# A parametric two-matrix stage behind attention and experts: spelled-out order of work, precomputed sums of the second matrix, other engines for some sums and slopes

## The diff under test

The sums of the second matrix's blocks are no longer made by GpSimd in the last group: VectorE makes them during the first four experts, two chunks at a time, they are stored to DRAM (`sums_o`) and loaded with the matrix. From the second group on, GpSimd makes the four sums of y's blocks that VectorE made. In the first pass the order on ScalarE, VectorE and in the store queue is spelled out per chunk and differs from the one before; so are the last group and the first steps of the second pass, where the pieces of the second matrix are put one by one between the other work. Of the last group's slopes one half of the hidden width is now done in the first pass, the other remains late. TensorE's program is unchanged. Cut to its core:

```diff
+        sums_o = nc.dram_tensor("sums_o", (NP, P, 4, DM // 2), F32).ap()
...
+        blocks_o = late_w[2].rearrange("p (a i d) -> p a i d", a=2, i=4)
...
+                for i, (h, d) in enumerate(((0, 1), (1, 0), (1, 1), (0, 0))):
+                    sp.dma_start(blocks_o[:, :, i, :], WO[:, h, bass.ds(2 * k, 2), d * DM // 2:(d + 1) * DM // 2])\
+                      .then_inc(raw_loaded, 16)
...
+                sp.dma_start(sums_o[bass.ds(2 * k, 2)].rearrange("a p i d -> p a (i d)"),
+                             blocks_o.rearrange("p a i d -> p a (i d)")).then_inc(sums_stored, 16)
+                wait_apart(sp, sums_stored, 80 * k + 80)
...
+                if c < 2:
+                    sp.wait_ge(w_lo_ready, E * CH + 1)
+                else:
+                    sp.wait_ge(wo_lo_ready, 4 * (c - 2) + 4)
                 sp.dma_start(raw_o[c % 2][:], WO[:, :, c, :]).then_inc(raw_o_loaded[c % 2], 16)
+                if c < 2:
+                    sp.wait_ge(w_lo_ready, E * CH + 2)
+                sp.dma_start(sum_o[c % 2][:], sums_o[c]).then_inc(raw_o_loaded[c % 2], 16)
...
-            def sums_out(c):
-
-                raw, sums = raw_o[c % 2], sum_o[c % 2]
-                b11, b12, b21, b22 = raw[:, 0, 0:DM // 2], raw[:, 0, DM // 2:DM], raw[:, 1, 0:DM // 2], raw[:, 1, DM // 2:DM]
-                pool.wait_ge(raw_o_loaded[c % 2], 16 * (c // 2 + 1))
-                if c >= 2:
-                    pool.wait_ge(wo_lo_ready, 4 * c - 4)
-                pool.tensor_tensor(sums[:, 3, :], b12, b11, ALU.subtract).then_inc(sum_o_made, 1)
-                pool.tensor_tensor(sums[:, 0, :], b22, b12, ALU.subtract).then_inc(sum_o_made, 1)
-                pool.wait_ge(sum_o_made, 4 * c + 1)
-                pool.tensor_tensor(sums[:, 2, :], b22, sums[:, 3, :], ALU.subtract).then_inc(sum_o_made, 1)
-                pool.wait_ge(sum_o_made, 4 * c + 3)
-                pool.tensor_tensor(sums[:, 1, :], b21, sums[:, 2, :], ALU.subtract).then_inc(sum_o_made, 1)
...
+            def sum_y(g, i):
+
+                wait_apart(pool, yT_ready, 2 * g + 2)
+                if i in (1, 3):
+                    wait_apart(pool, t_ready, 4 * g + (1 if i == 1 else 2))
+                a, b = ((b12, b11), (b22, tT[:, 0]), (b22, b12), (b21, tT[:, 1]))[i]
+                pool.tensor_tensor(tT[:, i], a, b, ALU.subtract).then_inc(t_ready, 1)
+
+            with pool.Fori(1, B) as g:
+                for i in range(4):
+                    sum_y(g, i)
...
             def group(g):
+                if begun:
+                    high(g, P4)
+                copy_first(g, 0, P1)
+                if begun:
+                    high(g, P5)
+                    high(g, P7)
+                copy_first(g, 0, P6)
+                if begun:
+                    rectify(g - 1, NP - 2, 1)
+                    rectify(g - 1, NP - 1, 0)
+                copy_first(g, 0, P7)
+                copy_first(g, 1, P1)
+                if begun:
+                    rectify(g - 1, NP - 1, 1)
+                copy_first(g, 1, P6)
+                rectify(g, 0, 0)
+                copy_first(g, 1, P7)
+                copy_first(g, 2, P1)
+                copy_first(g, 2, P6)
+                rectify(g, 0, 1)
+                rectify(g, 1, 0)
+                copy_first(g, 2, P7)
+                copy_first(g, 3, P1)
+                rectify(g, 2, 0)
+                copy_first(g, 3, P6)
+                rectify(g, 1, 1)
+                copy_first(g, 3, P7)
+                copy_first(g, 4, P1)
+                rectify(g, 2, 1)
...
+                copy_first(g, 6, P7)
+                rectify(g, 6, 0)
+                copy_first(g, 7, P1)
+                high(g + 1, P1)
+                high(g + 1, P2)
+                copy_first(g, 7, P6)
+                high(g + 1, P3)
+                high(g + 1, P6)
+                copy_first(g, 7, P7)
...
+            def rectify_out(s, j, t0):
+
                 act.wait_ge(g_loaded[j], 32 * B + (256 if s >= 4 * B else 0))
                 if s > 4 * (B - 1):
-                    act.wait_ge(sloped, f0 - 8)
-                act.activation(neg_o[h][:, :, t0:], gq[j][h][:, :, t0:], ACT.Relu, scale=-1.0).then_inc(rectified_o, 1)
-                act.activation(gq[j][h][:, :, t0:], gq[j][h][:, :, t0:], ACT.Relu).then_inc(rectified_o, 1)
+                    act.wait_ge(sloped, 4 * (s - 4 * (B - 1)))
+                act.activation(neg_o[:, :, t0:], gq[j][1][:, :, t0:], ACT.Relu, scale=-1.0).then_inc(rectified_o, 1)
...
+            out_high(0, 0)
+            out_high(0, 1)
+            copy_first(B - 1, 0, P7)
+            copy_first(B - 1, 1, P1)
+            out_high(0, 2)
+            copy_first(B - 1, 1, P6)
+            out_high(0, 3)
+            rectify(B - 2, NP - 1, 1)
...
+                        dve.tensor_tensor(b11_o, b12_o, b11_o, ALU.subtract).then_inc(s1_made, 1)
+                        dve.wait_ge(s2_made, 2 * e + 1)
                         dve.tensor_tensor(sum_w[:, 3], raw_w[:, 1], sum_w[:, 1], ALU.subtract).then_inc(sums_made, 1)
+                        dve.wait_ge(s1_made, 2 * e + 2)
+                        dve.tensor_tensor(b12_o, b22_o, b12_o, ALU.subtract)
+                        dve.tensor_tensor(b22_o, b22_o, b11_o, ALU.subtract).then_inc(s2_made, 1)
+                        dve.wait_ge(s2_made, 2 * e + 2)
+                        dve.tensor_tensor(b21_o, b21_o, b22_o, ALU.subtract).then_inc(sums_made, 1)
...
+            def group(g):
                 begun = not (isinstance(g, int) and g == 0)
+                if begun:
+                    low(g, P7)
+                    second_half(g - 1, NP - 1)
+                first_quarter(g, 0)
+                fourth_sum(g, 0)
+                second_quarter(g, 0)
+                if begun:
+                    slope(g - 1, NP - 2, 1)
+                    slope(g - 1, NP - 1, 0)
+                second_half(g, 0)
+                first_quarter(g, 1)
+                if begun:
+                    slope(g - 1, NP - 1, 1)
+                fourth_sum(g, 1)
+                second_quarter(g, 1)
+                second_half(g, 1)
+                first_quarter(g, 2)
+                slope(g, 0, 0)
+                turn_y(g + 1, 0, 9)
+                turn_y(g + 1, 9, 17)
+                fourth_sum(g, 2)
+                second_quarter(g, 2)
+                slope(g, 1, 0)
+                second_half(g, 2)
+                first_quarter(g, 3)
+                slope(g, 0, 1)
+                fourth_sum(g, 3)
+                second_quarter(g, 3)
+                slope(g, 2, 0)
+                slope(g, 1, 1)
+                first_quarter(g, 4)
...
+                second_half(g, 6)
+                slope(g, 6, 0)
+                low(g + 1, P1)
+                low(g + 1, P2)
+                first_quarter(g, 7)
+                low(g + 1, P3)
+                fourth_sum(g, 7)
+                second_quarter(g, 7)
+                low(g + 1, P6)
+                low(g + 1, P4)
+                low(g + 1, P5)
...
+            def slope_out(s, j, t0):
+
+                dve.wait_ge(rectified_o, 2 * (s - 4 * (B - 1)) + 2)
                 for k in range(4):
+                    f = NP + 4 * (j % 2) + k
...
...
+            out_low(0, 0)
+            second_half(B - 1, 0)
+            first_quarter(B - 1, 1)
+            slope(B - 2, NP - 1, 0)
+            out_low(0, 1)
+            fourth_sum(B - 1, 1)
+            out_low(0, 2)
+            second_quarter(B - 1, 1)
...
```

More of the change, by code:

```diff
@@ L255, in build @@
         u2_o = at("u2_o", last_at + 8 * HALF, [P, 2 * P])
-        neg_o = [at(f"neg_o{i}", quarter + (1 + i) * 2 * HALF, [P, 4, 2 * P]) for i in range(2)]
+        neg_o = at("neg_o", quarter + 2 * HALF, [P, 4, 2 * P])
         orow = [at(f"orow_{i}", a, [P, 2, DM]) for i, a in enumerate((quarter, spare_lo + 2 * HALF))]
@@ L350, in build @@
         rectified, acts_made = [[sem(f"{n}{h}") for h in range(2)] for n in ("rectified", "acts_made")]
-        raw_o_loaded, sum_o_made = [sem(f"raw_o_loaded{i}") for i in range(2)], sem("sum_o_made")
+        raw_o_loaded = [sem(f"raw_o_loaded{i}") for i in range(2)]
         wo_hi_ready, wo_lo_ready = sem("wo_hi_ready"), sem("wo_lo_ready")
@@ L630, in _ @@
             load_y(1, range(QB))
-            for c in range(NP - 2):
-                store_acts(0, c)
+            store_acts(0, 0, 0)
+            store_acts(0, 1, 0)
+            store_acts(0, 0, 1)
+            store_acts(0, 2, 0)
+            store_acts(0, 1, 1)
+            store_acts(0, 2, 1)
+            store_acts(0, 3, 0)
+            store_acts(0, 3, 1)
+            store_acts(0, 4, 0)
+            store_acts(0, 4, 1)
+            store_acts(0, 5, 0)
+            store_acts(0, 5, 1)
+            store_acts(0, 6, 0)
             with sp.Fori(1, B - 1) as g:
@@ L635, in _ @@
                 load_y(g + 1, range(QB))
[L636 to L639, removed]
+                store_acts(g - 1, NP - 2, 1)
+                store_acts(g - 1, NP - 1, 0)
```

(304 more changed lines are left out.)

243 lines of the change are left out of this document (54 added, 189 removed).

## What the kernel has to compute

```python
B, H, S, Ns, D = 8, 8, 512, 32, 64          # attention
for e in range(8):                          # experts: w1 (512,1024), w2 (1024,512)
    mask = expert_idx == e
    h = np.maximum(x[mask] @ w1[e], 0.0)
    out[mask] = gate_w[mask, None] * (h @ w2[e])
# last stage: x (4608,512), w_in (512,2048), w_out (2048,512), alpha (2048)
h = x @ w_in
g = np.maximum(h, 0.0) + alpha * np.minimum(h, 0.0)
return (g @ w_out).astype(np.float32)
```

## Baseline

| | us |
|---|---|
| time, median of 3 runs (lowest, highest) | 1415.76 (1415.29, 1415.88) |
| the profiled execution's own time | 1417.38 |
| its span | 1415.6 |
| TensorE busy in the span | 1316.4 (93%) |
| VectorE, ScalarE, GpSimd busy in the span | 903.6, 684.2, 389.3 |
| from 770 to 980 us (first pass), of 210: TensorE, VectorE, ScalarE busy | 184.6, 149.7, 126.3 |
| one sum of y's blocks on VectorE (L1601 to L1608), mean | 0.72 |
| one sum of the first matrix's blocks on VectorE (L1571 to L1576), mean | 0.69 |

### Profiler output for the unedited kernel

How to read it: one execution, slowest core, us unless ns; L and a number is a source line. 1 busy time by engine, 2 the same in 40 slices (tenths; PEclk the granted TensorE clock), 3 DMA queues, 4 the chain that set the end, 5 groups by cost and what they waited for, 6 DMA issues and landing times.

```text
span 1415.6 us, 26910 instructions
## 1 busy us (share of the span) xinstructions
PE 1316.4 (93%) x9044; PEld 1196.4 (85%) x9045; DVE 903.6 (64%) x1397; ACT 684.2 (48%) x1226; POOL 389.3 (28%) x396
## 2 busy tenths in 40 slices
PE   8999899999899999997988988998969999999978
PEld 7888688888788888877977987888969999999878
DVE  7899742234645253475776776777777676767765
ACT  6887521123423232253665665665644454544553
POOL 3563111112211112121000000000165656565443
PEclk9999999999999999998999999999989999999999
DMA  7884541125575162432333424342456444344241
GB/s 269 287 279 156 180 162 44 37 75 193 171 239 184 67 220 76 156 91 64 111 112 102 126 92 120 110 124 109 132 178 194 146 121 133 119 148 131 91 89 31
DMA packets 148204, 193.52 MB, mean 137 GB/s; under 512 B 25536, under 2 KB 98240, under 8 KB 147648
## 3 DMA queue, kind: packets, MB, share of 16 engines
q1 hardware_dynamic: 140896, 172.41, 38.4%
q0 software_dynamic: 6112, 19.93, 4.2%
q10 hardware_dynamic: 1152, 0.66, 0.2%
HBM read 125.07 MB, written 67.37 MB: 136 GB/s over the span
## 4 chain that ended last, share of the span: by engine, by line
PE 62%; DVE 15%; issue 10%; ACT 5%; DMA 4%; POOL 3%; DVEq 1%; ACTq 0%; SPq 0%; POOLq 0%
PE ps_p L405 9%; PE ps_p L407 9%; PE ps_p L406 9%; PE ps_h L405 5%; PE ps_h L407 5%; PE ps_h L406 5%; PE ps_y L405 5%; PE ps_y L407 5%; PE ps_y L406 4%; DVE gb L1637 3%; PE ps_hT L1960 2%; DMA acts<-gb 2%; DVE a_lo L1630 2%; DVE yT L1594 1%; ACT gb L1097 1%
## 5 line engine op out<-in xcount | busy, mean ns | idle before, releaser
L405 PE MATMUL ps_p<-b_hi,w_hi 128*128 128x272 f32 x896 | 267.1, 298 | 52.7 <-ACT part L1084 33.9
L405 PE MATMUL ps_p<-w_hi,a_hi 128*128 128x256 f32 x952 | 271.2, 285 | 25.0 <-DVE a_lo L1630 23.7
L407 PE MATMUL ps_p<-w_hi,a_lo 128*128 128x256 f32 x952 | 269.8, 283 | 0.0
L406 PE MATMUL ps_p<-w_lo,a_hi 128*128 128x256 f32 x952 | 269.1, 283 | 0.0
L407 PE MATMUL ps_p<-b_hi,w_lo 128*128 128x272 f32 x896 | 261.8, 292 | 0.0
L406 PE MATMUL ps_p<-b_lo,w_hi 128*128 128x272 f32 x896 | 261.3, 292 | 0.0
L405 PEld LDWEIGHTS ps_p<-b_hi,w_hi 128*128 128x128 f32 x896 | 172.3, 192 | 63.6 <-ACT part L1084 39.1
L405 PEld LDWEIGHTS ps_p<-w_hi,a_hi 128*128 128x128 f32 x952 | 181.9, 191 | 28.1 <-DVE a_lo L1630 27.7
L406 PEld LDWEIGHTS ps_p<-w_lo,a_hi 128*128 128x128 f32 x952 | 182.0, 191 | 0.0
L407 PEld LDWEIGHTS ps_p<-w_hi,a_lo 128*128 128x128 f32 x952 | 181.8, 191 | 0.0
L1630 DVE TENSOR_TENSOR a_lo<-gs,a_hi 128x512 fp32r<-128x512 f32 x136 | 110.8, 831 | 104.9 <-ACT a_hi L1118 104.8
(11 more groups left out here) (279 smaller groups left out, 2666.7 us busy)
## 6 DMA issues: line engine op xcount, KB each, us to landing
acts<-gb SPq DMA_DIRECT2D x128, 272.0 KB, 2.1
stage<-in_moe_w SPq DMA_DIRECT2D x32, 1024.0 KB, 5.5
gq<-acts SPq DMA_DIRECT2D x64, 512.0 KB, 4.8
xN_all<-in_xN SPq DMA_DIRECT2D x8, 1024.0 KB, 6.1
rows_x<-xrow SPq DMA_DIRECT2D x32, 256.0 KB, 2.7
out_rows<-orow SPq DMA_DIRECT2D x16, 512.0 KB, 5.7
yz<-rows_y SPq DMA_DIRECT2D x30, 256.0 KB
xs_all<-in_xT SPq DMA_DIRECT2D x7, 1024.0 KB, 6.6
```

The source lines that it names most:

```text
L405: pe.matmul(out, s_hi, m_hi, start=start, stop=False, skip_group_check=resumed)
L406: pe.matmul(out, s_hi, m_lo, start=False, stop=False, skip_group_check=resumed)
L407: return pe.matmul(out, s_lo, m_hi, start=False, stop=stop, skip_group_check=resumed)
```

## Measured

Faster: a run takes 5.4% less time than it did.

The changed kernel takes 1339.26 us (1338.15 to 1340.09) beside 1415.53 us for the one before on the same chip: ratio 0.9462, 95% interval 0.9446 to 0.9478, 76 us less, where 1382 us (about 34 less) and a range of 1354 to 1404 us were forecast.

The account below looks back on a forecast made before the run. TensorE was taken to bound the last stage's first pass but to be starved by ScalarE's late copies, an order problem; 1415.8 - 25 - 8 - 4 + 3 gave about 1382 us, range 1354 to 1404.

Parts of the forecast that it names:

- the first pass's term: First pass of the last stage: new order and GpSimd taking y's sums return 25 of 39 us of TensorE's waits.
- The discount: First pass: only a part of the 39 us counted, 25 us, since GpSimd beside VectorE may stretch some operations.
- GpSimd's sums for y: First pass: four sums of about 0.72 us per group leave VectorE, 2.9 us of roughly 42 us per group.
- The fear that GpSimd stretches its operations: First pass: GpSimd doing y's sums beside VectorE may stretch some of VectorE's operations.
- The border of the passes: Between the passes, where TensorE stands 11.1 us and then gets 0.70 of its clock: about 8 us returned.
- the second reason: Border of the passes: the piecewise order should return about 8 us, alongside GpSimd's chain leaving that place.
- The end: End of the kernel, where TensorE waits 12.2 us: half of the late rectifying and slopes goes, perhaps 4 us.
- The experts' price: Four experts: four more VectorE subtractions of about 0.69 us each and 8 MB more to move, 3 us in all.
- The four terms: Whole kernel: first pass 25 us, border 8 us and end 4 us gained, experts 3 us lost.
- The strongest way to slower: First pass: order fits badly or GpSimd's sums slow VectorE, 64 chunks 0.5 us longer each, about 1438 us; slower 0.09.

## Review

### Why the gain was twice what was forecast

The forecast was 1382 us (1354 to 1404), the measured time 1339.3. The main cause of the 76 us is the order of the first pass's steady groups: put into the old kernel alone it gave 55 us (1415.8 to 1360.9 us), and taken out of the new kernel alone it cost 57.7 us. The step that failed is the size of the first pass's term: 25 us, two thirds of the waits that the profile shows, where the pass became 61.4 us shorter, 54.0 of them by the order alone.

- **What bounds the kernel there** was named rightly: TensorE starved in the first pass, because ScalarE, which takes its instructions in order, stood at a rectify whose buffer was still held by a slope of VectorE, with the copies TensorE waits for behind it. From 680 to 940 us ScalarE's waits for slopes fell from 76.9 to 15.5 us. Sending each rectify one copy earlier on ScalarE, and nothing else, brought 31 us back onto the first pass. The forecast said that most rectifies start later now. By the two programs 7 of the 16 in a group do, all of the half whose sums are ready last; 6 of the other half start earlier. Each half's `neg` is now asked for about once per chunk, where the old order rectified the same half twice around one copy, so that the second had to wait for the first one's slope. What the new orders of VectorE and of the store queue bring by themselves wasn't measured. By the programs the old order on VectorE can't run beside the new one on ScalarE: a rectify would wait for a slope that VectorE sends behind an addition that needs a later copy of ScalarE.
- **The size of that term failed:** 25 us were forecast by taking two thirds of 39 us of visible waits. Two steps were wrong. The discount, made because GpSimd might stretch VectorE's operations, had no row behind it: in the steady groups all the waits went. And the waits were taken for the whole loss, though the count of matmuls stood beside them: 1756 in 260 us, where 2081 fit, is 40.6 us lost against 30.3 us of waits. Counted for the pass, 2688 matmuls at 8.0 per us need 336 us, and the pass took 406.5: 70 us were to be had, 61 came. The Trainium skill, "Perfetto Trace Analysis", section "Identifying the Most-Contended Engine", advises judging TensorE by the rate of its work and the busy share of its weight loads rather than of its matmuls. The trace agrees for the loads: their idle time there is 260 - 222.7 = 37.3 us, nearer to 40.6 than the matmuls' 30.3.
- **GpSimd's sums for y** were counted as a contributor. They are worth nothing that the runs can tell: 1416.3 us alone against 1415.8, and the changed kernel with those sums back on VectorE takes 1339.9 against 1339.3 us. VectorE was called nearly full; it was busy 149.7 of 210 us before, and with the new order and all its sums it is busy 222.6 of 260 us and keeps up. The fear that GpSimd stretches its operations was right in kind: the 18 of 98 slopes that overlapped a sum of GpSimd took 1269 in place of 778 ns, which cost TensorE nothing there (no wait from 680 to 940 us).
- **The border of the passes** was forecast at 8 us and gave 9.2: in the second pass's first 40 us 306 matmuls run where 228 ran. Two reasons were given, and the number came close partly by luck, because the first of them, the second matrix's sums leaving GpSimd's chain, was wrong: with these sums back on GpSimd 307 matmuls run there. With the late half of the slopes put back there are 295, and with the new order in the first seven groups alone TensorE still waits 9.8 us. So the second reason is left, by elimination: the spelled-out order of the last group and the first steps closed the gap. The sums read from memory save 9.6 us elsewhere, 7.2 of them within the last group. The clock of 0.70 that the forecast read behind the wait is the mean of 10 us in which TensorE mostly stood.
- **The end** was forecast at 4 us and gave 12.0: 743 matmuls run in the last 100 us where 641 ran, at 8.5 per us. One half of the late slopes put back costs 12.2 us of the time. The place was right, the size off by three: a third of TensorE's 12.2 us of visible waits was counted as gain, while the parts of gaps that look busy and the clock (0.97 before, 0.94 with the half put back, 1.00 now, over the last 100 us) come back with them.
- **The experts' price** was 3 us and came to 5.3 us between these two traces, 6.2 us in the mean of three traces without the early sums and six with them made where the change makes them. Almost all of it is one wait, 10.1 in place of 3.8 us, in one short expert: 2.4 us for four subtractions and 3.9 us for blocks that landed late. An average over the experts doesn't show it. The extra traffic was put at 8 MB; the pages show 8.4 MB more read and 4.2 MB more written. Spreading the sums so that this expert has none took the time to 1335.6 us.
- The four terms add up, each counted by itself: 61.4 + 9.2 + 12.0 - 5.3 = 77.3 us, the difference of the spans. Of the first pass's 61.4 us the order of the first seven groups gives 54.0; of the other 7.4 us 4.5 lie in the first group, where TensorE's wait for the rests of y is 5.2 in place of 9.7 us, and 2.8 in the last. With the changed kernel's orders but without the early sums the pass is 354.7 us long, so the last group's new order alone doesn't bring these 7.4 us; the early sums are needed for them.

The strongest way to slower, each of the 64 chunks 0.5 us longer, didn't occur: six of the eight groups take 42.0 us, the time that the forecast said 336 matmuls need.

### What to carry to other kernels

When TensorE should be saturated, price a stretch by its count of matmuls against the densest stretch of the same shape, not by its visible waits: the waits held 30.3 of 40.6 us here. On ScalarE, which works in order, an instruction that waits for another engine delays all behind it; send it after those that TensorE needs, and look at its own waits (102.7 us here) even if the engine is half idle. Moving y's sums to a free engine was worth nothing here, neither before the order was right nor after. Work that is placed in each of several stages is priced at the shortest of them, not at the mean.

### What the runs showed of the hardware

- The visible waits of TensorE are less than what it loses. In the kernel with the rectifies one copy earlier, at a granted clock of 1.00, 21 waits of 13.7 us in all stood beside a loss of 22.9 us of matmuls. The records give a matmul 288 ns while the pace is 125 ns, and its end is modelled, so the first 163 ns of each gap look busy: 27 gaps longer than a record hold 18.6 us, and 44 shorter ones, in which no wait shows, 4.4 us.
- While TensorE stood for 11.1 us at the old kernel's border (from 1050.2 us on), the clock granted fell from 1.00 to 0.50, the lower of its two levels (1.2 and 2.4 GHz). It was still 0.50 from 1061 to 1063 us, when 8 matmuls ran, and 1.00 from 1067 to 1069 us with 19. In the first 40 us of the second pass 228 matmuls ran where 306 run now, 9.2 us at 8.5 per us.
- GpSimd's subtractions of 128x544 took 1.51 to 1.61 us in the mean, where VectorE needs 0.72. VectorE's slopes, with two inputs from SBUF, took 778 ns alone and 1269 ns in the mean beside one of them; its additions with one input from PSUM stayed at 436 ns. Its `b_lo` operations, at 721 ns, never ran beside one, so they tell nothing of this.
